# The transpose of the normed unit at the end of TensorE's step, state sum and decay in halves, decay inputs by place

### What is the reference?

```python
mag = np.sqrt(a_re * a_re + a_im * a_im)
scale = np.minimum(mag, 0.999) / (mag + 1e-06)
a_re_n, a_im_n = (a_re * scale, a_im * scale)
for t in range(S):                      # S is the complex state, 48 x 48 for each head
    S_re, S_im = (ar * S_re - ai * S_im + kv, ar * S_im + ai * S_re)
    y[:, :, t] = np.einsum('bhd,bhde->bhe', q[:, :, t], S_re)

x = y.transpose(0, 2, 1, 3).reshape(B * S, H * D)
rms = np.sqrt(np.mean(x * x, axis=-1, keepdims=True) + 1e-06)
xn = x / rms * rms_g
g = xn @ w_gate
x = (g / (1.0 + np.exp(-g)) * (xn @ w_val)) @ w_out      # block 1

h = x @ w_in
out = (np.maximum(h, 0.0) + np.log1p(np.exp(-np.abs(h)))) @ w_out   # block 2
```

### What was edited?

- TensorE: `xt_of` goes from ahead of `outputs(m, 0)` to ahead of `outputs(m, 1)`, behind the third output block. ScalarE's `xh_of` and VectorE's `x_low` follow it toward the end of their steps; `scores(m, 0)` of the next step waits for the low part where `scores(m, 1)` did.
- VectorE: the state's decay is done in two halves, each waiting for its own half of `mm`; the second state sum goes to the start of the next step; several short operations and the gated products (`p_of`) take other places in the order.
- The decays come from DRAM ordered by place within the blocks of eight, as keys and queries do, so that VectorE scales them in plain order. ScalarE writes what the scans read in the order of time: the squared scale through a turned output, and the sum of squares by a copy to the new buffer `sn`. It also copies the scans' result to the order of rows ahead of the query product.
- SyncE: the next decays are loaded between the two halves of `mm`.

```diff
@@ -88,12 +88,12 @@
 
 LN_EXP = "natural_log_exp_and_others"
 
-ACT_FRONT = "sq ln r0 r02"
-ACT_PREP = "w2 sc2 nim lnp g0"
+ACT_FRONT = "sq ln r0 r02 sn"
+ACT_PREP = "w2 sc2 nim lnp g0 pr"
...
 ACT_X = "ssq ln r0"
 DVE_X = "ms a b z xn"
@@ -159,6 +159,7 @@
         a_in = sb("a_in", [P, 2, NJ * CH])
         kq_in = sb("kq_in", [P, 2, NJ * CH])
         front = sb("front", [P, 3, NJ * CH])
+        sn = sb("sn", [P, NJ * CH])
         prep = sb("prep", [P, 10, NJ * CH])
         SC2, SC, A, E, PR = prep[:, 2, :], prep[:, 3, :], prep[:, 4:7, :], prep[:, 7:9, :], prep[:, 9, :]
         p2 = sb("p2", [P, 2, BK // 2, NC])
@@ -286,8 +287,11 @@
         def by_parity(ap):
             return ap.rearrange("p z (k h c) -> p h z k c", h=2, c=NC)
 
+        def by_time(ap):
+            return ap.rearrange("p (c i) -> p i c", i=BK)
+
         def by_place(ap):
-            return ap.rearrange("p z (c i) -> p z i c", i=BK)
+            return ap.rearrange("p (i c) -> p i c", i=BK)
 
         def by_row(ap):
             return ap.rearrange("p (i j b) -> p j i b", i=BK, j=NJ)
@@ -363,15 +367,15 @@
                 if m is not None:
                     load_v(m)
                     load_mm(m, 0, 1 - par)
+                if n is not None and not (isinstance(n, int) and n + 1 >= NU):
+                    load_a(n + 1)
+                if m is not None:
                     load_mm(m, 1, 1 - par)
                 if n is not None:
                     load_kq(n)
                 if w1 is not None:
-                    load_a(n + 1)
                     load_w1(w1 + 1)
                     load_w1(w1 + 2)
-                elif n is not None and not (isinstance(n, int) and n + 1 >= NU):
-                    load_a(n + 1)
                 if n is not None:
                     store_pk(n, par)
 
@@ -553,7 +557,8 @@
                 act.wait_ge(a_loaded, 16 * (n + 1))
 
                 need(act, aprep.sem, aprep.at("w2", n - 1))
-                need(act, dprep.sem, dprep.at("scan2", n - 1))
+                need(act, dprep.sem, dprep.at("sc", n - 1))
+                need(act, afront.sem, afront.at("sn", n - 1))
                 done(act.activation(front[:, 0:2, :], a_in[:, :, :], ACT.Square, accum_out=asum[:, :]), afront)
 
             def front_ln(n):
@@ -566,13 +571,17 @@
                 act.wait_ge(afront.sem, afront.at("r0", n))
                 done(act.activation(front[:, 2, :], front[:, 1, :], ACT.Square), afront)
 
+            def in_time(n):
+                need(act, dprep.sem, dprep.at("scan2", n - 1))
+                done(act.activation(by_time(sn[:, :]), by_place(front[:, 0, :]), ACT.Copy), afront)
+
             def mid_w2(n):
                 act.wait_ge(dprep.sem, dprep.at("z", n))
                 done(act.activation(A[:, 0, :], front[:, 1, :], ACT.Square, scale=5e-7, bias=half[:, 0:1]), aprep)
 
             def mid_rest(n):
                 act.wait_ge(dprep.sem, dprep.at("sc", n))
-                done(act.activation(SC2, SC, ACT.Square), aprep)
+                done(act.activation(by_time(SC2), by_place(SC), ACT.Square), aprep)
                 act.wait_ge(dprep.sem, dprep.at("an", n))
                 done(act.activation(A_odd[:, 0], A_odd[:, 1], ACT.Copy, scale=-1.0), aprep)
 
@@ -582,6 +591,9 @@
                 done(act.activation(lnp[:, :], blocks(PR)[:, :, CH - 1], ACT.Ln, bias=tiny[:, 0:1]), aprep)
                 act.wait_ge(aprep.sem, aprep.at("lnp", n))
                 done(act.activation(g0[:, :], lnp[:, :], ACT.Exp, scale=-0.5), aprep)
+
+            def products_by_row(n):
+                done(act.activation(rows(SC2), PR.rearrange("p (j b i) -> p j i b", j=NJ, i=BK), ACT.Copy), aprep)
 
             def x_sums(x):
                 need(act, y_copied, 2 * (x + 1))
@@ -668,18 +680,19 @@
                     w_rsqrt(n)
                 if m is not None:
                     kt_copy(m, 0)
+                if n is not None:
+                    products_by_row(n)
                 if more:
                     front_sq(n + 1)
                     front_ln(n + 1)
                     front_r0(n + 1)
+                    in_time(n + 1)
                 if T is not None:
                     hi(T, 3 * i + 1)
                 if last:
                     w2_hi_of(3 * i)
                 if w1 is not None:
                     w1_hi(w1 + 1)
-                if x is not None:
-                    xh_of(x, par, col, T)
                 if m is not None:
                     y_copy(m, 0)
                 if T is not None and i == 0:
@@ -694,6 +707,8 @@
                     hi(T, 3 * i + 2)
                 if last:
                     w2_hi_of(3 * i + 1)
+                if x is not None:
+                    xh_of(x, par, col, T)
                 if m is not None:
                     y_copy(m, 1)
 
@@ -722,6 +737,7 @@
             front_sq(0)
             front_ln(0)
             front_r0(0)
+            in_time(0)
             step(0, None, None)
             step(1, 0, None)
             with act.Fori(0, LEAD - 2) as k:
@@ -848,14 +864,14 @@
                                               op0=ALU.add, op1=ALU.mult))
 
             def scaled_a(n):
-                tt(A_at[:, 2:0:-1], by_place(a_in[:, :, :]), by_place(prep[:, 3:4, :]).broadcast_to([P, 2, BK, NC]),
-                   ALU.mult, "sc", n)
+                tt(A[:, 2:0:-1, :], a_in[:, :, :], prep[:, 3:4, :].broadcast_to([P, 2, NJ * CH]), ALU.mult, "sc", n)
 
             def scan(n, j):
                 if j == 0:
                     dve.wait_ge(aprep.sem, aprep.at("sc2", n))
+                    dve.wait_ge(afront.sem, afront.at("sn", n))
                 cols = slice(j * CH, (j + 1) * CH)
-                tick(dve.tensor_tensor_scan(PR[:, cols], front[:, 0, cols], SC2[:, cols], 1.0, ALU.mult, ALU.mult))
+                tick(dve.tensor_tensor_scan(PR[:, cols], sn[:, cols], SC2[:, cols], 1.0, ALU.mult, ALU.mult))
 
             def limit_end(n):
                 dve.wait_ge(dprep.sem, dprep.at("scan2", n))
@@ -984,7 +1000,8 @@
 
             def query(n):
                 dve.wait_ge(kq_loaded, 16 * (n + 1))
-                tt(rows(SC2), PR.rearrange("p (j b i) -> p j i b", j=NJ, i=BK), rows(kq_in[:, 1, :]), ALU.mult)
+                dve.wait_ge(aprep.sem, aprep.at("pr", n))
+                tt(SC2, SC2, kq_in[:, 1, :], ALU.mult)
 
             def keys(n, z):
                 tt(rows_of(z, 0), by_row(E[:, z, :]), rows(kq_in[:, 0, :]), ALU.mult, "D0", n)
@@ -995,12 +1012,12 @@
             def rows_of(z, first):
                 return pk[:, z, :, first:first + CH].rearrange("p j (i b) -> p j i b", i=BK)
 
-            def decay(m):
-                dve.wait_ge(mm_loaded[0], 32 * (m + 1))
-                dve.wait_ge(mm_loaded[1], 32 * (m + 1))
-                need(dve, s_added, 2 * m)
-                dve.tensor_tensor(state[:, :, :], state[:, :, :],
-                                  mm[:, :, 2 * CH:2 * CH + 1].broadcast_to([2 * D, H, D]), ALU.mult).then_inc(decayed, 1)
+            def decay(m, hf):
+                dve.wait_ge(mm_loaded[hf], 32 * (m + 1))
+                need(dve, s_added, 2 * m + hf - 1)
+                heads = slice(hf * HH, (hf + 1) * HH)
+                dve.tensor_tensor(state[:, heads, :], state[:, heads, :],
+                                  mm[:, heads, 2 * CH:2 * CH + 1].broadcast_to([2 * D, HH, D]), ALU.mult).then_inc(decayed, 1)
 
             def mask(m, hf):
                 dve.wait_ge(sc_done, 2 * m + hf + 1)
@@ -1061,6 +1078,9 @@
                     newton(n)
                     inverse(n)
                     limits(n)
+                if m is not None and not (isinstance(m, int) and m == 0):
+                    state_add(m - 1, 1)
+                if n is not None:
                     scale(n)
                 if T is not None:
                     p_of(T, 3 * i)
@@ -1076,76 +1096,82 @@
                     fours_products(n)
                     fours(n)
                     total_products(n)
+                if m is not None:
+                    decay(m, 0)
+                if n is not None:
                     total(n)
+                if T is not None:
+                    p_of(T, 3 * i + 1)
+                if n is not None:
                     after_products(n, 1)
                 if m is not None:
                     mask(m, 0)
-                    decay(m)
                 if n is not None:
                     after_sums(n, 1)
                 if x is not None:
                     x_mean(x)
+                if n is not None:
+                    after_products(n, 2)
+                if n is not None and not (isinstance(n, int) and n + 1 >= NU):
+                    sum_of(n + 1)
+                if x is not None:
                     x_first(x)
-                if n is not None:
-                    after_products(n, 2)
-                if x is not None:
-                    x_second(x)
                 if n is not None:
                     end_1(n)
```

(78 more changed lines are left out.)

### Where does the old version spend its time?

The page is one execution under the profiler, slowest core; times in us unless marked ns, Lnnn a source line. Parts: engine busy times, 40 slices in busy tenths (PEclk is TensorE's granted clock), DMA queues, the critical chain, the costliest instruction groups (busy, mean ns, idle before and its releaser), DMA issues.

```text
span 1288.1 us, 18819 instructions
## 1 busy us (share of the span) xinstructions
PE 1117.6 (87%) x5495; PEld 940.5 (73%) x5495; DVE 751.8 (58%) x2204; ACT 617.9 (48%) x1136; POOL 307.4 (24%) x260
## 2 busy tenths in 40 slices
PE   0444469999999899989898999998999999999996
PEld 0444457777777777777777788887888888888885
DVE  7788878798888798889889841121222222222211
ACT  2233334444444444444444433345666666666664
POOL 0023331111111111111111111464333333333332
PEclk9999998898999899999899899999999999999999
DMA  2444442242333323333332230232010101010000
GB/s 70 118 134 129 130 117 55 75 122 79 88 104 93 91 70 113 91 85 96 95 99 83 68 93 1 77 119 87 1 50 1 50 1 50 0 49 0 24 1 25
DMA packets 63850, 91.22 MB, mean 71 GB/s; under 512 B 4624, under 2 KB 53648, under 8 KB 63760
## 3 DMA queue, kind: packets, MB, share of 16 engines
q1 hardware_dynamic: 63760, 90.15, 24.2%
HBM read 60.89 MB, written 29.24 MB: 70 GB/s over the span
## 4 chain that ended last, share of the span: by engine, by line
issue 30%; PE 26%; DVE 19%; DMA 11%; POOL 9%; SPq 2%; ACT 1%; DVEq 1%; POOLq 0%; ACTq 0%
PE gbank L1303 13%; POOL pl L539 9%; DVE prep L819 8%; DMA rows_scratch<-pk 6%; DMA mm<-rows_scratch 5%; DVE pk L819 4%; PE xbank L1332 3%; PE xbank L1331 3%; PE ybank L1303 3%; PE xbank L1335 2%; SPq L336 1%; DVE xn L1039 1%; PE sbank L1343 1%; DVE state L1002 1%; DVE at L1009 1%
## 5 line engine op out<-in xcount | busy, mean ns | idle before, releaser
L1303 PE MATMUL gbank<-xh,slab 128*128 128x512 f32 x1296 | 426.0, 411 | 1.9 <-issue 1.9
L1303 PE MATMUL ybank<-ph,slab 128*128 128x512 f32 x1020 | 319.2, 394 | 4.9 <-ACT ytile L645 4.0
L1303 PEld LDWEIGHTS gbank<-xh,slab 128*128 128x128 f32 x1296 | 255.4, 200 | 55.1 <-issue 2.1
L1303 PE MATMUL gbank<-xl,slab 128*128 128x512 f32 x648 | 262.2, 405 | 0.0
L514 POOL TENSOR_TENSOR pl<-hid,ph 128x512 fp32r<-128x512 f32 x72 | 107.3, 1490 | 535.9 <-ACT ph L638 535.9
L1303 PEld LDWEIGHTS ybank<-ph,slab 128*128 128x128 f32 x1020 | 189.3, 189 | 43.0 <-issue 5.6
L1303 PE MATMUL ybank<-pl,slab 128*128 128x512 f32 x510 | 199.3, 391 | 0.0
L539 POOL TENSOR_TENSOR pl<-hid,ph 128x512 fp32r<-128x512 f32 x96 | 125.7, 1309 | 267.0 <-ACT ph L756 267.0
L1187 DVE SCALAR_TENSOR_TENSOR hid<-gbank,hid 128x512 f32<-128x512 f32 x72 | 49.8, 691 | 214.4 <-ACT hid L747 214.4
L1303 PEld LDWEIGHTS gbank<-xl,slab 128*128 128x128 f32 x648 | 128.6, 198 | 29.1
L1050 DVE TENSOR_TENSOR hid<-gbank,hid 128x512 f32<-128x512 f32 x72 | 49.7, 691 | 115.7 <-PE gbank L1303 112.8
(11 more groups left out here) (124 smaller groups left out, 1561.9 us busy)
## 6 DMA issues: line engine op xcount, KB each, us to landing
rows_scratch<-pk SPq DMA_DIRECT2D x24, 771.0 KB, 5.0
mm<-rows_scratch SPq DMA_DIRECT2D x96, 192.8 KB, 4.0
a_in<-in_a SPq DMA_DIRECT2D x24, 384.0 KB, 5.3
kq_in<-in_kq SPq DMA_DIRECT2D x24, 384.0 KB, 4.9
ytile<-in_w SPq DMA_DIRECT2D x36, 192.0 KB, 4.3
prep<-in_w SPq DMA_DIRECT2D x32, 192.0 KB, 2.6
y_scratch<-ytile SPq DMA_DIRECT2D x7, 768.0 KB, 5.8
v_in<-in_v SPq DMA_DIRECT2D x24, 192.0 KB, 4.6
```

The source lines that it names most:

```text
L1303: last = pe.matmul(out, slab[:, slot + part, cols], x, start=f, stop=l)
```

### How fast was the old version?

| | |
|---|---|
| median of 3 runs | 1287.45 us (1284.3 to 1287.48) |
| profiled execution | 1289.8 us, span 1288.1 us |
| PE busy | 1117.6 us (87%) |
| PE weight load busy | 940.5 us (73%) |
| DVE busy | 751.8 us (58%) |
| ACT busy | 617.9 us (48%) |
| POOL busy | 307.4 us (24%) |
| store of `pk`, 771.0 KB, from issue to landing | 5.0 us |
| load of `mm`, 192.8 KB, from issue to landing | 4.0 us |

### What was predicted before the run?

TensorE and VectorE nearly tie, with VectorE deciding how much gain arrives: a 28.4 us step, 2.6 less over 17 steps, saves 44 us, early steps 7 us. 1287 - 44 - 7 = 1236 us, range 1217 to 1262.

### What happened to the run time?

Change in run time: -6.7%.

The changed kernel took 1200.29 us (median of 4 runs, 1199.98 to 1201.7) against 1287.17 us before: a ratio of 0.9332 (95% interval 0.9316 to 0.9348), 87 us less. The profiled execution has a span of 1199.9 us, and the granted clock averages 0.993 of full speed instead of 0.965.

A forecast was written before the change was run, and what follows sets the result against it.

The forecast's parts named there:

- The wait: TensorE's step with block 1: moving the transpose takes the wait for the normed unit, 1.6 us a step, off TensorE's order.
- The clock: Gate matmuls behind that wait: 5.7 us ran at 0.72, at full clock 4.1 us, another 1.6 us a step.
- VectorE as the limit: Steps with block 1: VectorE near 26 us busy, about 27 with gaps, decides how much of TensorE's gain arrives.
- the growing wait for stored rows: TensorE, each step: low part comes later, ahead of keys and queries; wait grows from 0.7 to over 1 us.
- The forecast's fear: Low part holds last keys and queries; load 3 us late every step, step 31.6 us, 1298 us; slower had 0.07.
- The prices of VectorE's operations: VectorE, each step: decay inputs in plain order 1.09 instead of 1.64 us; query product from 915 to about 550 ns.
- Two half decays: VectorE, each step: splitting the state's decay into halves costs some 0.15 us more.
- Before block 1: Before 240 us: shorter VectorE work and no wait at the step's end give perhaps 1.2 us in 6 steps, 7 us.

### Why was the prediction wrong: the right cause, valued too low?

The forecast was 1236 us, range 1217 to 1262; the kernel took 1200.3 us (1287.2 before). The forecast takes 51 us off, the change took off 87. The main cause of the gain is that TensorE no longer stands for the normed unit in the middle of its step: with the transpose moved and nothing else, the kernel took 1243.4 us against 1291.9 us, over half of the 87 us. On top of it, splitting the state sum and decay brought about 8 us, the rest of the new order about 20 and the decays' ordering by place about 10. What follows goes through the steps of the forecast.

**The wait.** The forecast took 1.6 us of wait a step off TensorE's order. Right: in 18 steps with block 1 it stood 31.7 us before and not at all after, and no large wait took its place (8.8 us in all, 6.1 of them for the state sum).

**The clock.** The forecast valued the half-clock stretch behind the wait at 1.6 us a step. It had read one step, where 5.7 us of matmuls ran at 0.72. Over all 18 steps the granted clock averaged 0.93, and TensorE's busy time for the same instructions fell from 519.4 to 479.4 us, 2.2 us a step. The clock was at half in 17 stretches, 82 us together, and six of them were twice or three times as long as the one that was read. This term was 0.6 us a step too small, some 11 us of the miss. A kernel that kept the order and fed TensorE two useless products a step while it waited took 1260.1 against 1291.9 us, with the clock back at 0.99, so this part is shown by itself.

The Trainium skill, "TensorE: Matmul & The Clock Gate", section "HAM oscillation — how this bites in real kernels", describes a kernel whose waits for data, some 3 to 5 us each, throttle the array anew in every round, and prices this at half of the throttled time. The trace agrees in kind, though no wait for the normed unit here was longer than 2.6 us: the slow stretch came back in nearly every step. Half of the 75 us at half clock that are gone is an estimate of 37.5 us by that price; TensorE's busy time fell by 40.1 us.

**VectorE as the limit, and the growing wait for stored rows.** This is the step that failed most. The forecast had 3.2 us a step coming from wait and clock, but allowed only 2.6, since it put VectorE's floor at 27 us and let the wait for the stored rows grow from 0.7 to over 1 us because the low part came later: a step of 28.4 us. Measured were 27.1 us, 77 us less in 18 steps against the 44 us forecast in 17. VectorE's own need was about right, 25.2 us busy and 1.9 us of gaps and waits. But TensorE, busy for 26.6 us, ties with it, and nothing had to be added on top: the wait for stored rows went from 12.3 us in 18 steps to 0.7 us. Per step, the 4.3 us of gain are 1.8 from the wait for the normed unit, 2.2 from the clock and 0.6 from the wait for stored rows, less 0.3 for a new wait for the state sum.

The stored rows are a loop across engines: TensorE's scores of the second half, VectorE's mask, the keys and queries, the store, the load, and TensorE's turning of the loaded rows in the next step. Medians of the 18 steps, in us behind the start of these scores, and TensorE's total wait for the rows:

| kernel | mask | store issued | rows turned | wait for rows |
|---|---|---|---|---|
| before | 2.2 | 7.4 | 16.6 | 12.3 |
| transpose moved, nothing else | 3.2 | 8.8 | 18.0 | 7.2 |
| changed kernel, decays in time order again | 1.9 | 8.0 | 17.0 | 10.4 |
| changed kernel | 1.6 | 7.2 | 16.1 | 0.7 |

The forecast's fear came true for the move alone: the store went out 1.4 us later, though the moved transpose now also fills this stretch on TensorE and the wait for the rows shrank. The rest of the change took the delay back. The query product, which stood right ahead of the second mask, now comes before the gated product, and one more short operation (`odd`) comes after the mask; the ordering by place takes another 0.8 us off. The forecast moved the low part back and left the rest of the order where it was.

**The other parts.** The prices of VectorE's operations were close: 949 ns for the scaling (1.09 us forecast) and 549 ns for the query. Two half decays took 0.15 us more than the whole one by their median (348 against 547 ns), as forecast, but 0.44 us more by their mean of 495 ns, as 4 of 30 took 1.45 us. What the parts are worth is not a sum of terms. Alone in the kernel before, the ordering by place took it from 1291.9 to 1281.3 us; on top of the moved transpose in the old order it made it slower (1250.4 against 1243.4 us), with 7.1 us more of TensorE's busy time at a lower clock, while VectorE stood 14.7 instead of 2.9 us for ScalarE, whose chain the extra copy of 0.93 us makes longer; that this chain lowered the clock is likely but not shown. In the full new order the removal of the ordering by place cost about 10 us. Splitting state sum and decay, on top of the moved transpose, brought about 8 us, at least 3 of them before block 1. The remaining 20 us come with the new order of VectorE's short work and the earlier load of the decays. The forecast gave this order no term of its own. The likeliest reason is that the next unit's sum of squares comes earlier and that the query no longer stands right ahead of the second mask (in 18 steps the transpose stood 13.8 us for that mask with the move alone, and not at all after); which of them counts for how much is open.

**Before block 1.** Forecast 7 us; measured 12 us (first mask of unit 5 at 190.2 instead of 202.5 us). VectorE's idle time for the state sum, 22.1 us there, fell to 0.5 us. Here too the whole order counts: the move alone brought 2 us of the 12, with state sum and decay in halves 5, and everything but the ordering by place 8.

### What carries over to other kernels?

A wait on TensorE is paid twice when the clock falls behind it: take the mean granted clock over the whole stage, not over one step, and compare the busy time of the same instructions at both levels. When two engines nearly tie, moving the wait alone leaves the next chain in its place; follow that chain through the helper engine before adding work there, since the same ordering of the decays, with its two copies on ScalarE, gained about 10 us in one order and lost 7 us in another. When a change delays one link of a loop across engines, look for what else in the same diff leaves that loop before adding the delay to the step.

### What did the runs show of the hardware?

In the 18 steps of the kernel before, TensorE's granted clock fell to half in 17 stretches, though its waits for the normed unit, one a step, were at most 2.6 us long. Useless products while it waits, 76 matmul records of 0.49 us in the whole run, sped the kernel up by 2.2% (interval 1.7 to 2.7%).

A VectorE scan, whose two inputs lie in SBUF, took over three times as long when it started just behind a subtraction of GpSimd. In the changed kernel one scan took 0.42 us and the next 1.52 us, beside a subtraction that ran from 459.26 to 460.73 us:

```profile
458.71 0.42 DVE L874 TENSOR_TENSOR_SCAN prep<-sn,prep 128x128 f32<-128x128 f32 x1
...
459.49 1.52 DVE L874 TENSOR_TENSOR_SCAN prep<-sn,prep 128x128 f32<-128x128 f32 x1
```

```profile
459.26 1.47 POOL L518 TENSOR_TENSOR pl<-hid,ph 128x512 fp32r<-128x512 f32 x1 [7.56 <-ACT ph L650]
```

The Trainium skill, "SBUF — State Buffer", section "Who interferes with whom", states that a VectorE instruction with two SBUF inputs contends with a GpSimd instruction that reads SBUF, and calls the port pair that they share an exclusive lock. These lines agree, the scan ending 0.3 us after the subtraction; in the 18 steps each of the 15 scans that took over 0.8 us overlapped one, and the other 36 took 0.42 us at most. A copy on ScalarE that turns the order of a 128x384 tile took 0.96 us where the plain square took 0.52 us.
